# Subtracting the weight blocks earlier in GpSimd's queue, in the opening of an attention and dense-layer kernel

## The edit

On GpSimd the two `weights_lo` of a block change their places in the opening. Before, the pair of block q-1 stood behind KEYS of unit q (slot 2q), and the last pair behind the opening. Now the up block's subtraction stands at stage STATE of unit q (slot 2q+1) and the down block's at stage VALUES of the same unit (slot 2q+2), which is the first stage of that slot and so stands before ARGS of unit q+1. GpSimd has no work of its own in STATE and VALUES. The counts awaited on `whi_act` are the same for each block; the number and the form of the instructions don't change.

```diff
         for slot in range(ALONE_SLOTS):
             for uq, stage in att_stages(slot, ALONE, ALONE_PITCH):
                 attention(uq, uq, 0, stage, uq > 0, True)
-                if stage == KEYS and uq > 0:
-                    weights_lo(uq - 1, 2 * uq - 1, up_lo, up_raw, up_hi)
-                    weights_lo(uq - 1, 2 * uq, dn_lo, dn_raw, dn_hi)
-        weights_lo(UPG - 1, 2 * UPG - 1, up_lo, up_raw, up_hi)
-        weights_lo(UPG - 1, 2 * UPG, dn_lo, dn_raw, dn_hi)
+                if stage == STATE:
+                    weights_lo(uq, 2 * uq + 1, up_lo, up_raw, up_hi)
+                if stage == VALUES:
+                    weights_lo(uq, 2 * uq + 2, dn_lo, dn_raw, dn_hi)
```

## What the kernel has to compute

```python
for t in range(S):                                   # attention, per batch and head
    m_new = np.maximum(f_gate[:, :, t] + m, i_gate[:, :, t])
    f_stab, i_stab = np.exp(f_gate[:, :, t] + m - m_new), np.exp(i_gate[:, :, t] - m_new)
    C = f_stab * C + i_stab * outer(vt, kt);  n = f_stab * n + i_stab * kt
    y[:, :, t] = sigmoid(o_gate[:, :, t]) * (C @ qt) / max(abs(n @ qt), 1.0)
x = y as (1536 tokens, 320)
h = x @ w_in;  x = (h * sigmoid(1.702 * h)) @ w_out  # the dense pair
p = domain_probs / (domain_probs.sum(-1, keepdims=True) + 1e-9)
out = sum(p[:, e:e+1] * (np.maximum(x @ w1[e], 0) @ w2[e]) for e in range(4))
```

## Baseline

| | before |
|---|---|
| time, median of 3 runs | 658.15 us (656.36 to 659.07) |
| the profiled execution's own time | 659.07 us |
| its span in the trace | 657.3 us |
| TensorE busy (matmuls) | 613.0 us, 93% |
| VectorE busy | 286.3 us, 44% |
| ScalarE busy | 169.4 us, 26% |
| GpSimd busy | 183.7 us, 28% |
| mean granted TensorE clock | 0.994 of full speed |

### One profiled run, no edit

One profiled execution on the slowest core, in us unless ns is written; L12 is line 12 of the kernel. 1 busy time (PEld: TensorE's weight loads), 2 busy tenths in 40 slices (PEclk: granted clock), 3 DMA queues, 4 the chain that ended last, 5 costly groups with the idle time before them and its releaser, 6 DMA issues.

```text
span 657.3 us, 9849 instructions
## 1 busy us (share of the span) xinstructions
PE 613.0 (93%) x3748; PEld 550.0 (84%) x3748; DVE 286.3 (44%) x521; ACT 169.4 (26%) x360; POOL 183.7 (28%) x117
## 2 busy tenths in 40 slices
PE   3775999999999999879999999999999999999998
PEld 2674798897888977769899999999989999999998
DVE  2767354454544555664533333333333333333333
ACT  2353444224433333221211121111111111111120
POOL 3567553332633413665211232032320000000000
PEclk9999999999999999999999999999999999999999
DMA  5594333320230001123010011101110000000012
GB/s 194 190 312 145 85 94 93 94 76 17 92 92 0 0 21 40 77 88 129 1 48 9 32 50 40 38 12 40 49 42 1 1 0 1 1 0 1 1 41 80
DMA packets 11603, 38.25 MB, mean 58 GB/s; under 512 B 1552, under 2 KB 3504, under 8 KB 11568
## 3 DMA queue, kind: packets, MB, share of 16 engines
q1 hardware_dynamic: 11568, 37.75, 17.9%
HBM read 35.68 MB, written 2.06 MB: 57 GB/s over the span
## 4 chain that ended last, share of the span: by engine, by line
PE 62%; issue 18%; DVE 8%; POOL 8%; DMA 2%; ACT 2%; SPq 0%; POOLq 0%; ACTq 0%; DVEq 0%
PE bank L400 10%; PE bank L402 10%; PE bank L401 10%; PE bank L392 7%; PE bank L391 7%; PE bank L393 7%; POOL g_lo L216 4%; PE bank L388 4%; PE bank L389 4%; DVE g_lo L216 2%; DVE yatt L645 2%; POOL qc L783 2%; DVE gbuf L665 1%; ACT gbuf L544 1%; DMA qk<-qk_d 1%
## 5 line engine op out<-in xcount | busy, mean ns | idle before, releaser
L400 PE MATMUL bank<-dn_hi,g_lo 128*128 128x320 f32 x576 | 181.8, 316 | 7.7 <-DVE ysum L673 6.2
L402 PE MATMUL bank<-dn_hi,g_hi 128*128 128x320 f32 x576 | 178.9, 311 | 0.0
L401 PE MATMUL bank<-dn_lo,g_hi 128*128 128x320 f32 x576 | 178.7, 310 | 0.0
L587 ACT ACTIVATE g_hi<-bank 128x512 fp32r<-128x512 f32 x96 | 57.4, 598 | 273.6 <-PE bank L393 273.6
L749 DVE SCALAR_TENSOR_TENSOR g_lo<-bank,g_hi 128x512 fp32r<-128x512 f32 x96 | 66.3, 692 | 119.9 <-ACT g_hi L587 119.7
L400 PEld LDWEIGHTS bank<-dn_hi,g_lo 128*128 128x128 f32 x576 | 108.8, 189 | 11.0 <-DVE ysum L673 6.9
L391 PE MATMUL bank<-xT,up_hi 128*128 128x512 f32 (+1 forms) x288 | 113.1, 393 | 0.0
L392 PE MATMUL bank<-xT,up_lo 128*128 128x512 f32 (+1 forms) x288 | 113.1, 393 | 0.0
L393 PE MATMUL bank<-xT,up_hi 128*128 128x512 f32 (+1 forms) x288 | 112.8, 392 | 0.0
L401 PEld LDWEIGHTS bank<-dn_lo,g_hi 128*128 128x128 f32 x576 | 108.9, 189 | 1.0
L402 PEld LDWEIGHTS bank<-dn_hi,g_hi 128*128 128x128 f32 x576 | 108.9, 189 | 0.0
(11 more groups left out here) (99 smaller groups left out, 574.1 us busy)
## 6 DMA issues: line engine op xcount, KB each, us to landing
up_raw<-up_d SPq DMA_DIRECT2D x12, 768.0 KB, 5.5
dn_raw<-down_d SPq DMA_DIRECT2D x12, 640.0 KB, 4.0
negB<-floors_d SPq DMA_DIRECT2D x12, 512.0 KB, 3.8
kvo<-kvo_d SPq DMA_DIRECT2D x12, 488.0 KB, 6.2
qk<-qk_d SPq DMA_DIRECT2D x24, 160.0 KB
carB<-carries_d SPq DMA_DIRECT2D x24, 80.0 KB
out_d<-acc SPq DMA_DIRECT2D x2, 640.0 KB, 3.3
out_d<-acc SPq DMA_DIRECT2D x4, 160.0 KB, 1.8
```

What stands on the lines that cost most here:

```text
L400: mm(dst[:, 0:DM], g_lo[:, par, f, toks], dn_hi[s][:, f, :], start=f == 0, stop=False)
L401: mm(dst[:, 0:DM], g_hi[:, par, f, toks], dn_lo[s][:, f, :], start=False, stop=False)
L402: last = mm(dst[:, 0:DM], g_hi[:, par, f, toks], dn_hi[s][:, f, :], start=False, stop=f == NF - 1)
L587: go(g_hi[:, j % 2, f, :], UPB[f][:, :], ACT.Relu).then_inc(hi2_done, 1)
```

## Forecast, written ahead of the run

The prediction took the kernel around the change to be bound by a loop through four engines, not by TensorE. A dense part starting 1.8 us later, added to 658.15 us, gave 660.0 us, range 656.8 to 663.5.

## Timing with the edit

Change in run time: +0.53%.

| | before | after |
|---|---|---|
| median of 11 runs | 657.13 us (655.6 to 659.07) | 659.92 us (658.69 to 663.09) |
| ratio after / before | | 1.0053, 95% interval 1.0038 to 1.0067 |
| span of the profiled execution | 657.3 us | 660.2 us |
| first dense matmul starts | 66.41 us | 68.87 us |
| from there to the end of the span | 590.9 us | 591.3 us |

The kernel became about half a per cent slower. The two medians stand at 1.0042 to each other; the ratio on record is a little larger, with 28 runs of the kernel after on record, whose median is 660.54 us. 2.46 of the 2.9 us by which the two spans differ arise before the first dense matmul; the stretch behind it is as long as before to within 0.4 us. VectorE's busy time fell by 14.6 us, and the kernel was still slower.

A forecast was written before the change was run, and what follows sets the result against it.

The forecast's parts named there:

- GpSimd's stretches hold VectorE's product of two SBUF tiles: Opening, line 645: the product ends only when GpSimd's stretch ends, 7.71 us beside the subtractions against 0.49 us alone.
- Unit 0 gains: Opening, unit 0: subtractions end at 24.8 us, mask, query and keys by 27.9, line 645 near 28.2 instead of 31.26.
- A loop closes, one turn is 14.5 us: Opening: unit q's subtractions wait on unit q-1's transposes, and unit q+1's steps wait on those subtractions; 14.5 us a turn.
- The last product slips in between a pair's two subtractions: Opening, line 645 gets in between two subtractions, as at 62.70 (1.20 us); if held, about 3 us later and 663 us.
- The dense part starts 1.8 us later, and the rest only shifts: End of opening: dense tiles start at about 68.2 us instead of 66.41; the back-to-back matmuls after that only shift.
- within 0.5%: Whole kernel: time changes by no more than 0.5% either way; chance 0.60.
- slower by over 0.5%: Whole kernel: time rises by more than 0.5%; chance 0.30.

## Afterwards

### Why the prediction was right

The main cause, outright: the change put each unit's subtractions on GpSimd ahead of the next unit's query product, and so closed a loop over GpSimd, TensorE and ScalarE that costs 14.66 us a turn. It was paid twice, between the query products of units 1, 2 and 3, after the query product of unit 1 had already come 3.41 us later behind unit 0's subtractions. Each weight block's two subtractions (3.43 + 3.12 us) wait for ScalarE's conversion, the conversion waits for the previous unit's transposes, these wait behind the current unit's products, and the next unit's mask and query product now wait behind the subtractions. With the conversions also put ahead of ScalarE's gate the turn was 11.54 us and the time 653.72 us; with only the up subtraction moved the last turn was 11.84 us and the time 652.75 us. The kernel before took 658.40 us beside these two, and 657.13 us beside the kernel after, which took 659.92.

- **"GpSimd's stretches hold VectorE's product of two SBUF tiles."** Right. That product (line 645) took 7.71, 0.49, 5.96 and 1.20 us in the four units before and 1.82, 1.21, 1.21 and 1.20 us after. With ScalarE's conversions put early and GpSimd's order left as before it took 12.23 us in unit 2, and TensorE waited 10.31 us for it. The Trainium skill, "SBUF — State Buffer", section "Who interferes with whom", says that a VectorE instruction with two SBUF inputs contends with a GpSimd instruction that reads SBUF, and its section "SBUF: two separate sides" that the shared pair of ports goes to whichever starts first, for the whole instruction. The trace agrees on the partners. On the length it shows more than one instruction: the 12.23 us go over the boundaries at 53.99, 56.83 and 60.20 us between GpSimd's subtractions.
- **"Unit 0 gains."** Right in direction, undersized: its product ended at 25.23 us, where 28.2 was forecast and 31.26 measured before. It was let in at the boundary between the down subtraction and the mask (24.84 us), not only behind the keys. But nothing of it reached the end: the transposes that need it stand behind products that wait for the query product, and started at 30.35 us. The loads of unit 2, which are issued when this product ends, left at 25.26 instead of 31.29 us, but the query product of unit 2 now stands behind the subtractions until 40.81.
- **"A loop closes, one turn is 14.5 us."** Right: 14.66 us, twice. The query products of units 1, 2 and 3 were forecast at 25.9, 40.6 and 55.0 us and started at 26.15, 40.81 and 55.47 (before: 22.74, 39.23, 48.55). TensorE, ScalarE and GpSimd are in the turn, with no VectorE instruction.
- **"The last product slips in between a pair's two subtractions."** Right: 65.17 + 1.20 = 66.37 us, 0.4 us behind the start of the second one (65.97). Had it been held to that one's end at 69.11, the dense part would have started some 2.7 us later still.
- **"The dense part starts 1.8 us later, and the rest only shifts."** The direction is right and the size somewhat short: 2.46 us later (68.87), and 0.4 us more over the rest of the span. The missing 0.66 us lies in small terms: INTER takes 1.94 us when TensorE comes to it from a wait (1.78 was used), which with some 0.04 us between the steps makes the turn 14.66 instead of 14.5, twice; and the mask took 1.34 instead of 1.09 us where VectorE was let in.
- **The time.** 660.0 was forecast and 659.92 measured. That it is so close is luck: the forecast added 1.8 us to a median of 3 runs of 658.15, and the measured step is 2.8 us on a median of 11 runs of 657.13 (by the ratio 0.53%, 0.38 to 0.67%). A base 1 us too high made up for a step 1 us too small. The interval lies on both sides of 0.5%, so it is not settled whether the step falls in "within 0.5%", which was given 0.60, or in "slower by over 0.5%", which was given 0.30.

Why so much less VectorE time gave nothing back: the holds that it took away did stand on the path of the kernel before, and the loop cost more than they had. These are rows of the kernel before, which show what was on that path:

```profile
22.74 1.28 POOL L783 TENSOR_TENSOR qc<-qk,carB 104x512 f32<-104x512 f32 x1 [2.69 <-issue]
...
31.29 0.33 SPq L234 DMA_DIRECT2D negB<-floors_d  x1
...
39.15 2.08 PE L330 MATMUL bank<-qk 40*128 40x128 f32 x16 [3.59 <-DMA qk<-qk_d]
39.23 1.27 POOL L783 TENSOR_TENSOR qc<-qk,carB 104x512 f32<-104x512 f32 x1 [3.02 <-issue]
...
42.84 5.83 DVE L617 TENSOR_TENSOR state<-state,decay 128x168 f32<-128x168 f32 x1 [0.28 <-PE bank L342]
...
51.12 5.96 DVE L645 TENSOR_TENSOR yatt<-yatt,floor 128x320 f32<-128x320 f32 x1
```

The loads of unit 2 were issued at 31.29 us, when unit 0's held product had ended (31.26), and both TensorE and GpSimd then began unit 2 as its queries landed, at 39.15 and 39.23 us. Behind that came one state product, held for 5.83 us, and unit 2's product, held for 5.96 us. The prediction named neither the wait for these loads nor the held state product; it did without them because it took the times before as they were read. After the change the three held products took 1.82, 0.33 and 1.21 us. Taken stretch by stretch, from one recurring step to the next:

| stretch | before | after | difference |
|---|---|---|---|
| start to the query product of unit 1 | 22.74 us | 26.15 us | +3.41 |
| to that of unit 2 | 16.49 us | 14.66 us | -1.83 |
| to that of unit 3 | 9.32 us | 14.66 us | +5.34 |
| to the first dense matmul | 17.86 us | 13.40 us | -4.46 |
| sum | 66.41 us | 68.87 us | +2.46 |

Before, the hold in unit 0 and the wait for the loads behind it made the second stretch long, and the hold in unit 2 the last; these two are what the change won. But the third had been short, because mask, query product and keys of unit 3 stood before unit 2's subtractions and behind only unit 1's, which waited for nothing; it now costs a full turn, and the first lost what unit 0's subtractions take ahead of unit 1's steps.

### What to carry to other kernels

When background work is moved forward in an in-order queue, write down what it waits for, and follow that wait back: if it comes from this same queue's previous step, the work and its wait are paid on every turn, even where the engine has idle time enough. Place the work where its input was ready long ago, or make the input early first; with the conversions early, the same new order was 0.7% faster than the kernel before, and moving only the up block's half of the work 0.9%. And a drop in an engine's busy time says little while those records include time in which it is held: look at the spacing of one recurring instruction instead.

### What the runs showed of the hardware

VectorE is not always let in at the boundary between two GpSimd instructions. Over back-to-back subtractions its product of two SBUF tiles was held across three boundaries (12.23 us, where it takes 0.49 alone). Its state product, line 617, was held too: 5.83 us where it takes 0.32 or 0.33. In other places it got in at a boundary, at the price of 0.2 to 0.3 us for the GpSimd instruction behind it: the second subtraction took 3.12 to 3.14 us instead of 2.88, the mask 1.34 instead of 1.09. In the pairs of units 1 to 3 after the change, the second subtraction's input became ready only while the first was running (the down conversion of unit 1 ended at 34.78 us, in the middle of 33.27 to 36.70); in the pairs with no opening both inputs had been ready before. That it is this wait in GpSimd's queue that opens the boundary fits these cases, but it was only argued: no run changed it alone, and two boundaries fit it less well. The mask at 24.84 us after the change had its own load early: issued at 11.23 us, and no load of that tile took over 8.5 us to land, so it was there before the subtraction in front began at 21.99; VectorE got in all the same. And in the kernel with early conversions and the old order the down conversion of unit 3, awaited by the GpSimd instruction after next, ended at 55.28 us in the middle of the subtraction from 53.99 to 56.87; the boundary at 56.83 stayed closed. What opens a boundary stays open.
